# First loads in longer runs, first queries transposed by TensorE, and items moved by a step, in an attention block followed by two feed-forward layers

### Which function is being tuned?

```python
a = exp(phi - max(phi, axis=2)); a = a / (sum(a, axis=2) + 1e-9)
k_m = einsum('bhsm,bhsd->bhmd', a, k)
v_m = einsum('bhsm,bhsd->bhmd', a, v)
scores = matmul(q, k_m.T) / sqrt(64)
attn = exp(scores - max(scores)); attn = attn / (sum(attn) + 1e-9)
x = matmul(attn, v_m)                    # to (4608, 512)
h = x @ moe_w_in;   x = where(h > 0, h, exp(min(h, 0)) - 1) @ moe_w_out
h = x @ moe2_w_in;  out = (h * clip(h + 3, 0, 6) / 6) @ moe2_w_out
```

### Which lines change?

The first two groups' values are loaded densely, in one transfer each with runs of 6 x 64 floats instead of four transfers with runs of 64 floats; the sums of their exponentials come from a reduce on VectorE and a product with a column of ones (first_memory). The queries of the first half are loaded as rows by two transfers, one for each queue, instead of 16 transfers with runs of 32 floats, transposed by 24 matmuls with the identity (first_queries), and copied to qT by VectorE and ScalarE. In the sync queue the load of the third block of w_in goes ahead of the keys and values of group 2, the second block of w_out ahead of the fourth of w_in, and the second queries no longer wait for qT_made. In the first half items 2 and 3 go from steps 1 and 4 to steps 4 and 8; in every odd half item 0 goes from step 9 to step 8.

```diff
+        q_first = place("q_first", [2, MAC, CH // 2, DH], F32, a_first)
...
+        q_first_d = q.rearrange("b (i gi) (n p j) d -> p b gi n i (j d)", gi=2, n=2, j=CH // 2)
...
         def items_in(u, parity):
             if isinstance(u, int) and u == 0:
-                return {1: 2, 4: 3}
+                return {4: 2, 8: 3}
...
-            return {9: 0, 12: 1, 15: 2} if parity else {1: 3}
+            return {8: 0, 12: 1, 15: 2} if parity else {1: 3}
...
+            def first_memory(g, t):
+
+                pe.wait_ge(a_exp_made, g + 1)
+                pe.wait_ge(t.kv_loaded, 32)
+                for j in range(CH):
+                    for h in range(MAC):
+                        lm = slice(h * M, (h + 1) * M)
+                        nc.tensor.matmul(t.ps_kv[lm], t.rows[0:ROWS, h, j], keys_values(t, h, j, True),
+                                         start=(j == 0), stop=(j == CH - 1))
+                pe.wait_ge(first_sums_made, g + 1)
+                nc.tensor.matmul(t.ps_a_sum, t.row_max, one[0:ROWS], start=True, stop=True).then_inc(kv_done, 1)
+
+            def first_queries():
+
+                pe.wait_ge(q_first_loaded, 32)
+                for i in range(MAC):
+                    for j in range(CH // 2):
+                        for gi in range(2):
+                            rows = slice(gi * DH, (gi + 1) * DH)
+                            mm = nc.tensor.matmul(ps[rows, q_bank(i), j * ROWS:(j + 1) * ROWS], q_first[0:ROWS, gi, i, j],
+                                                  ident[0:ROWS, 0:ROWS], start=True, stop=True)
+                    mm.then_inc(q_first_done, 1)
...
             def item_banks(u, f):
...
-                elif f == 9:
+                elif f == 8:
                     pe.wait_ge(kvT_made, g + 1)
...
                 elif f == 1:
-                    pe.wait_ge(w1_lo_made, 2 * item_index(u, 0, items_in(u, 0)[f]))
+                    pe.wait_ge(w1_lo_made, 2 * (2 * u + 3))
...
-            for stage in MEMORY:
+            for stage in (S_MAX, S_SUB):
                 memory(0, stage, A)
                 memory(1, stage, B_)
+            first_queries()
+            pe.wait_ge(zeros_ready, ZEROS)
+            first_memory(0, A)
+            first_memory(1, B_)
+            memory(0, S_KMT, A)
+            memory(1, S_KMT, B_)
...
             act.dma_start(B_.rows[0:ROWS], phi_d[:, 0, 1]).then_inc(B_.phi_loaded, 16)
+            act.dma_start(q_first[0:ROWS, 1], q_first_d[:, 0, 1, 0]).then_inc(q_first_loaded, 16)
             act.dma_start(B_.k[0:ROWS], k_d[:, 0, 1]).then_inc(B_.kv_loaded, 16)
-            for h in range(MAC):
-                act.dma_start(B_.v[0:ROWS, h, :, 0:DH], v_d[:, 0, 1, h]).then_inc(B_.kv_loaded, 16)
+            act.dma_start(B_.v_first[0:ROWS], v_d[:, 0, 1]).then_inc(B_.kv_loaded, 16)
...
-            for stage in MEMORY:
-                memory(0, stage, A, 0)
-                memory(1, stage, B_, 1)
+            memory(0, S_SUB, A, 0)
+            memory(1, S_SUB, B_, 1)
+            for i in range(2, 4):
+                act.wait_ge(q_first_done, i + 1)
+                dst, src = q_columns(i)
+                op = nc.scalar.copy(dst, src)
+            op.then_inc(qT_made, 1)
...
             for stage in MEMORY:
                 if stage == S_KV:
+                    for g, t in enumerate((A, B_)):
+                        dve.wait_ge(a_exp_made, g + 1)
+                        nc.vector.tensor_reduce(t.row_max.rearrange("p (h m) -> p h m", m=M),
+                                                t.rows[0:ROWS].rearrange("p h j m -> p h m j"), AX.X, ALU.add)\
+                            .then_inc(first_sums_made, 1)
+                    for i in range(2):
+                        dve.wait_ge(q_first_done, i + 1)
+                        dst, src = q_columns(i)
+                        op = nc.vector.tensor_copy(dst, src)
+                    op.then_inc(qT_made, 1)
...
             sp.dma_start(A.rows[0:ROWS], phi_d[:, 0, 0]).then_inc(A.phi_loaded, 16)
+            sp.dma_start(q_first[0:ROWS, 0], q_first_d[:, 0, 0, 0]).then_inc(q_first_loaded, 16)
             sp.dma_start(A.k[0:ROWS], k_d[:, 0, 0]).then_inc(A.kv_loaded, 16)
-            for h in range(MAC):
-                sp.dma_start(A.v[0:ROWS, h, :, 0:DH], v_d[:, 0, 0, h]).then_inc(A.kv_loaded, 16)
-            load_q(0, 0)
+            sp.dma_start(A.v_first[0:ROWS], v_d[:, 0, 0]).then_inc(A.kv_loaded, 16)
             load_in(0, 0, w1_in_loaded[0])
             load_in(1, 0, w1_in_loaded[1])
             load_out(0, 0)
             sp.wait_ge(kv_done, 1)
-            load_memory(1, 0)
+            sp.dma_start(A.rows[0:ROWS], phi_d[:, 1, 0]).then_inc(A.phi_loaded, 16)
             load_in(2, 0, w1_in_loaded[2])
+            load_keys_values(1, 0)
+            load_out(1, 0)
             load_in(3, 0, w1_in_loaded[3])
-            sp.wait_ge(qT_made, 2)
             load_q(0, 1)
-            for i in range(1, 4):
+            for i in range(2, 4):
                 load_out(i, 0)
             loads_behind(0, 1, 1)
```

More of the change, by code:

```diff
@@ L88, in build @@
         a_kv, a_q = 0, KV_BYTES
-        assert a_q + 2 * Q_BYTES <= W
+        a_first = a_q + 2 * Q_BYTES
+        assert a_first + 2 * MAC * CH // 2 * DH * 4 <= W
         at = 4 * W
@@ L131, in attention_set @@
             t.k_end = t.kv[:, MAC * CH * DH:K_WORDS]
+            t.v_first = t.kv[:, K_WORDS:K_WORDS + MAC * CH * DH].rearrange("p (h j d) -> p h j d", h=MAC, j=CH)
             t.v = t.kv[:, K_WORDS:K_WORDS + MAC * CH * VW].rearrange("p (h j d) -> p h j d", h=MAC, j=CH)
@@ L165, in build @@
         one_half = ctx.enter_context(nc.sbuf_tensor("one_half", [P, 1], F32))
+        one = ctx.enter_context(nc.sbuf_tensor("one", [P, 1], F32))
         ps = ctx.enter_context(nc.psum_tensor("ps", [P, 8, BANK], F32))
@@ L169, in build @@
         zeros_ready, ones_made = sem("zeros_ready"), sem("ones_made")
+        q_first_loaded, q_first_done = sem("q_first_loaded"), sem("q_first_done")
+        first_sums_made = sem("first_sums_made")
         w1_in_loaded = [sem(f"w1_in_loaded{i}") for i in range(FB)]
@@ L212, in build, with q_bank, q_columns, keys_values @@
         p_flat = p_sq[:].rearrange("p j m -> p (j m)")
-        def keys_values(t, h, j):
+        def q_bank(i):
+            return (HID, HID + 1, ACC + 2, ACC + 3)[i]
+        def q_columns(i):
+            return (qT[:, i].rearrange("p (r j) -> p j r", j=CH // 2),
+                    ps[:, q_bank(i), 0:HALF].rearrange("p (j r) -> p j r", j=CH // 2))
+        def keys_values(t, h, j, first=False):
             i = h * CH + j
+            if first:
+                return t.kv[0:ROWS, i * DH:i * DH + 2 * K_WORDS].rearrange("p (k c) -> p k c", k=2)[:, :, 0:DH]
             apart = K_WORDS + i
@@ L291, in memory @@
                     pe.wait_ge(a_exp_made, g + 1)
-                    pe.wait_ge(ones_made, 2)
-                    pe.wait_ge(t.kv_loaded, 16 * (1 + MAC) * nth_load(g))
+                    pe.wait_ge(ones_made, 1)
+                    pe.wait_ge(t.kv_loaded, 32 + 16 * (1 + MAC) * (g - 1))
                     for j in range(CH):
@@ L568, in _ @@
             act.dma_start(B_.rows[0:ROWS], phi_d[:, 0, 1]).then_inc(B_.phi_loaded, 16)
+            act.dma_start(q_first[0:ROWS, 1], q_first_d[:, 0, 1, 0]).then_inc(q_first_loaded, 16)
             act.dma_start(B_.k[0:ROWS], k_d[:, 0, 1]).then_inc(B_.kv_loaded, 16)
-            for h in range(MAC):
-                act.dma_start(B_.v[0:ROWS, h, :, 0:DH], v_d[:, 0, 1, h]).then_inc(B_.kv_loaded, 16)
+            act.dma_start(B_.v_first[0:ROWS], v_d[:, 0, 1]).then_inc(B_.kv_loaded, 16)
             act.wait_ge(zeros_ready, 1)
             nc.scalar.activation(g1[0][:, 0:1], one_half[:, 0:1], ACT.Exp)
-            for stage in MEMORY:
-                memory(0, stage, A, 0)
-                memory(1, stage, B_, 1)
+            memory(0, S_SUB, A, 0)
[5 more added lines that the diff above has]
+            op.then_inc(qT_made, 1)
+            memory(0, S_KMT, A, 0)
+            memory(1, S_KMT, B_, 1)
             softmax(0, S_EXP, 0)
@@ L624, in softmax @@
                     pairs = slice(0, 2) if stage == S_Q0 else slice(2, 4)
-                    dve.wait_ge(q_loaded[int(stage == S_Q1)], 128 * (v + 1))
-                    if stage == S_Q0 and beyond(v):
+                    dve.wait_ge(q_loaded[int(stage == S_Q1)], 128 * v)
+                    if stage == S_Q0:
                         dve.wait_ge(scores_done, v)
@@ L734, in _ @@
                 memory(1, stage, B_, 1)
-            for stage in SOFTMAX[:-1]:
+            for stage in (S_SCORES, S_NORM):
                 softmax(0, stage, 0)
@@ L772, in normalise, with ones @@
                 nc.gpsimd.tensor_tensor(p_sq[:], p_sq[:], by_square(p_inv), ALU.mult).then_inc(p_ready, 1)
-            def ones(t):
-                nc.gpsimd.memset(t.k_end[:], 0.0)
-                nc.gpsimd.memset(t.v[0:ROWS, :, :, DH:VW], 1.0).then_inc(ones_made, 1)
+            def ones():
```

(9 more changed lines are left out.)

### What does the profiler show before the change?

The page is one execution under the profiler, slowest core; times in us unless marked ns, Lnnn a source line. Parts: engine busy times, 40 slices in busy tenths (PEclk is TensorE's granted clock), DMA queues, the critical chain, the costliest instruction groups (busy, mean ns, idle before and its releaser), DMA issues.

```text
span 1537.0 us, 24660 instructions
## 1 busy us (share of the span) xinstructions
PE 1499.0 (98%) x9680; PEld 1306.2 (85%) x9680; DVE 660.1 (43%) x1180; ACT 623.5 (41%) x1284; POOL 126.1 (8%) x85
## 2 busy tenths in 40 slices
PE   3999999999999999999999999999999999999999
PEld 2889989889998989999988888888888888888887
DVE  4456565555656556555432222323232222323222
ACT  2655555555555555566632222222222222222222
POOL 0310000000000000003730000101010010101000
PEclk8899999999999999999999999999999999999999
DMA  9732233333222333141300101010100101010000
GB/s 230 190 63 51 52 62 55 71 71 66 59 53 47 61 70 71 28 155 47 126 1 3 53 0 55 1 55 0 55 0 0 55 0 55 0 55 0 27 0 27
DMA packets 155060, 79.49 MB, mean 52 GB/s; under 512 B 117072, under 2 KB 137552, under 8 KB 154960
## 3 DMA queue, kind: packets, MB, share of 16 engines
q1 hardware_dynamic: 151792, 76.67, 19.8%
q10 hardware_dynamic: 3168, 1.47, 0.5%
HBM read 59.24 MB, written 18.87 MB: 51 GB/s over the span
## 4 chain that ended last, share of the span: by engine, by line
PE 90%; ACT 3%; DVE 3%; SPq 2%; issue 1%; DMA 0%; POOL 0%; ACTq 0%; DVEq 0%
PE ps L270 30%; PE ps L272 29%; PE ps L271 29%; PE ps L329 1%; PE ps L297 1%; DVE g L675 1%; ACT g L513 1%; ACT g L511 1%; SPq L829 1%; PE ps L318 1%; SPq L842 1%; DVE w_lo L664 1%; DVE g_lo L682 1%; ACT g_hi L519 0%; DMA w_in_raw<-in_moe_w_in 0%
## 5 line engine op out<-in xcount | busy, mean ns | idle before, releaser
L270 PE MATMUL ps<-g_hi,w_out_lo 128*128 128x288 f32 x1024 | 313.6, 306 | 1.4 <-POOL w_out_lo L761 0.8
L271 PE MATMUL ps<-g_lo,w_out_hi 128*128 128x288 f32 x1024 | 301.9, 295 | 0.0
L272 PE MATMUL ps<-g_hi,w_out_hi 128*128 128x288 f32 x1024 | 301.8, 295 | 0.0
L688 DVE SCALAR_TENSOR_TENSOR g<-g,ps 128x512 f32<-128x512 f32 x144 | 99.1, 688 | 450.6 <-ACT g L525 450.6
L525 ACT ACTIVATE g<-ps,one_half 128x512 f32<-128x512 f32 x144 | 99.3, 690 | 465.7 <-PE ps L272 465.7
L270 PEld LDWEIGHTS ps<-g_hi,w_out_lo 128*128 128x128 f32 x1024 | 192.4, 188 | 38.8 <-issue 24.3
L270 PE MATMUL ps<-x_hi,w_in_lo 128*128 128x512 f32 x576 | 224.1, 389 | 0.0
L271 PE MATMUL ps<-x_lo,w_in_hi 128*128 128x512 f32 x576 | 224.1, 389 | 0.0
L272 PE MATMUL ps<-x_hi,w_in_hi 128*128 128x512 f32 x576 | 224.1, 389 | 0.0
L271 PE MATMUL ps<-w_out_lo,g_hi 128*128 128x512 f32 x576 | 224.1, 389 | 0.0
L270 PE MATMUL ps<-w_out_hi,g_lo 128*128 128x512 f32 x576 | 224.1, 389 | 0.0
(11 more groups left out here) (90 smaller groups left out, 1774.9 us busy)
## 6 DMA issues: line engine op xcount, KB each, us to landing
q_sq<-in_q SPq DMA_DIRECT2D x256, 36.0 KB, 1.9
layer_out<-y_sb SPq DMA_DIRECT2D x16, 576.0 KB, 3.0
x_raw<-layer_out SPq DMA_DIRECT2D x9, 1024.0 KB, 6.9
kv<-in_k SPq DMA_DIRECT2D x15, 576.0 KB, 5.5
kv<-in_v SPq DMA_DIRECT2D x60, 144.0 KB, 5.5
w_in_raw<-in_moe_w_in SPq DMA_DIRECT2D x8, 1024.0 KB, 8.1
w_out_raw<-in_moe_w_out SPq DMA_DIRECT2D x8, 1024.0 KB, 5.9
out<-out_sb SPq DMA_DIRECT2D x8, 1024.0 KB, 5.2
```

The costliest lines, as they stand in the source:

```text
L270: nc.tensor.matmul(dst, a_lo, b_hi, start=first, stop=False)
L271: nc.tensor.matmul(dst, a_hi, b_lo, start=False, stop=False)
L272: return nc.tensor.matmul(dst, a_hi, b_hi, start=False, stop=last)
L688: nc.vector.scalar_tensor_tensor(g, g, 1.0, hid(f, BLOCK), ALU.min, ALU.mult).then_inc(turn_over, 1)
```

### How fast was the old version?

| | |
|---|---|
| time, median of 3 | 1538.38 us (1538.25 to 1538.83) |
| the profiled execution's own time | 1538.7 us |
| its span | 1537.0 us |
| TensorE matmuls busy | 1499.0 us (98% of the span) |
| VectorE busy | 660.1 us (43%) |
| ScalarE busy | 623.5 us (41%) |
| GpSimd busy | 126.1 us (8%) |
| mean granted TensorE clock | 0.992 of full speed |
| chain that ended last | TensorE 90%, ScalarE 3%, VectorE 3%, sync queue 2%, issue 1% |
| TensorE idle where it waited for VectorE's w1_lo, 60 to 760 us | 6.2 us |

### What was expected?

TensorE was taken to set the end almost everywhere; start 3.5, w_in wait 5.3, clock and small idle 2.5 and odd halves 5.5 us sum to 16.8 us saved, so 1521.5 us, range 1516 to 1529 us.

### Faster or slower?

Change in run time: -0.53%.

| | before | after |
|---|---|---|
| time, median of 5 | 1538.38 us (1538.16 to 1541.08) | 1530.95 us (1529.93 to 1531.31) |
| the profiled execution's own time | 1538.7 us | 1529.93 us |
| its span | 1537.0 us | 1528.2 us |
| TensorE matmuls busy | 1499.0 us | 1501.4 us |
| VectorE, ScalarE, GpSimd busy | 660.1, 623.5, 126.1 us | 661.9, 624.1, 126.1 us |

The ratio is 0.9947, with a 95% interval of 0.9932 to 0.9961: faster by 0.5%, 7.4 us by the medians and 8.8 us by the two profiled executions. The forecast was 1521.5 us, with a range of 1516 to 1529 us; the time lies above the range.

The account below looks back on a forecast made before the run.

Parts of the forecast that it names:

- the start: Before the first half: values one to two us earlier, no query wait, first half near 29 us; 3.5 us saved.
- the term for w_in and the clock: First half: the 5.32 us wait for w_in's third block goes whole; clock and small idle add 2.5 us.
- the wait for queries: At the start, ahead of the first scores: TensorE's 1.4 us wait for the queries was to go.
- the added reduces and copies on VectorE: At the start: VectorE's extra work for values and queries was to fit under the loads.
- The wait for w_in: First half: TensorE's 5.32 us wait for w_in's third block was to go whole.
- The small idle: Behind the w_in wait in the first half: about 1 us of small TensorE idle was to come back.
- The reason given for the wait's going: w_in's third block is issued ahead of keys and values and needed three steps later, so its 5.32 us wait goes.
- The odd halves: Item at step 8 instead of 9 removes most of the scores' wait at step 10: 5.5 us.
- a row that holds something else as well: Profile row for the odd halves: TensorE waits 6.2 us in 8 places for w1_lo, read as step 10's scores.
- The other side: First half: late w_out and second queries stall VectorE and ScalarE, clock falls, time near 1545 us; at most 3 us expected.

### Why was the prediction wrong?

**The main cause.** The change gained 7.4 us and not 16.8 us above all because its new loading and transposing of the first queries delays the very values it was to bring earlier. Between the two profiled executions the gain is 8.8 us, 8.0 us less than forecast: 5.7 us of that are the start, where 3.5 us were to be gained and 2.2 us were lost, and 2.3 us the term for w_in and the clock. The first half started at 34.68 us, 2.16 us later than the 32.52 us before, where the forecast had it near 29 us. The change without its part for first values and queries, with all its reordering kept, took 1527.3 us (a gain of 11.3 us), and the change with the old queries alone took 1527.6 us against 1530.95 us for the whole.

**The step that failed: the start.** The prediction said that the values come one to two microseconds earlier, that the wait for queries goes, and that 3.5 us are saved. It counted the transfers and the lengths of runs, but not the order of bytes. Before, the 16 small query transfers stood behind the values in the queue, and the first weights behind those; the change puts 0.59 MB of queries ahead of keys and values, although the scores that need them come 8.5 us after the sums that need the values (25.14 and 16.61 us). The sums started at 16.61 us; with the old queries behind the dense values they started at 13.32 us, and the first half at 31.66 us. With the new query transfers kept and only put behind the values, the values had landed by 14.21 us, when the sums started; the time was 1530.2 us all the same, as the 4.11 us of TensorE's query transposes then lay between the memory and the scores. It was not the weights: held back until the values had landed, they left the sums at 16.59 us and the span at 1528.0 us. By bytes alone, 0.59 MB at the 267 GB/s of that stretch is 2.2 us of the 3.3 us between 13.32 and 16.61 us; what makes up the other 1.1 us is not settled.

**The 3.5 us were too much also without this fault.** Dense values alone do come one to two microseconds earlier, as predicted: behind them, with the old queries, the sums started at 13.32 and 13.47 us in two kernels, against 14.88 to 15.34 us in five kernels with the old values. But the first half then started at 31.66 and 31.33 us, against 31.68 to 32.54 us. Most of the lead was lost behind the sums: in the first of the two TensorE had the products with ones to do, waited 0.74 us for the queries, and 1.54 us for w_in, which stood behind the 16 query transfers. By the medians (1527.6 and 1526.4 us, against 1527.3 us with the old values) no gain of the dense values is clear of the spread.

Shorter runs do move fewer bytes. With the old values (runs of 64 floats, 256 B) and the new queries the traffic ran at 209 GB/s where it was 267 GB/s with the dense ones, and the sums started at 17.48 us, 0.9 us later. The Trainium skill (DMA: Bandwidth & Descriptors, Specifications) gives 512 B as the least transfer for line rate. The trace agrees that runs below it are slower (209 against 267 GB/s). Above it the rate was not the same everywhere either: runs of 1536 B moved 267 GB/s, the weights in rows of 2 KB 387 GB/s just after; as the weights also go to 128 partitions and not to 96, no run here shows that the length is the cause of this difference.

**A cost that was passed over.** The prediction said that the added reduces and copies on VectorE fit under the loads. They did. But the row sums also became two products with a column of ones on TensorE, one behind each group's values, each 0.59 us long with idle before it. They lie on the path: issued ahead of the values' sums, they let the first half start 1.2 us earlier, and the kernel took 1528.8 us; 0.7 us of the 1.2 us were left at the second layer. The wait for queries before was 1.41 us; the later landing of the values (1.27 us) and these products (1.2 us) together cost more.

**The wait for w_in went whole, but brought less behind it.** The prediction added 5.3 us for the wait, 1.5 us for the clock and 1 us of small idle, 7.8 us; the trace shows 5.47 us. The wait of 5.32 us is gone. The clock gave what was forecast: the same products of the first half were busy for 44.27 us before and 42.78 us after, 1.5 us less, as they stood 0.24 us apart for 4.6 us (from 34.7 to 39.3 us) and before for about 8.7 us (from 32.5 to 34.8 us and from 40.3 to 46.7 us). The small idle is what was mis-sized: instead of falling by 1 us, TensorE's other idle in the first half grew from 2.0 to 3.4 us. Of that 0.89 us is a wait for VectorE's g_lo at 40.67 us, which the kernel before does not have, and the wait for the softmax's rows was 0.59 us instead of 0.26 us. So the term was oversized by 2.3 us.

The reason given for the wait's going was half right. In the changed kernel the order of loads alone does it: with the items back at their old steps there was still no wait for w_in, and the time was 1531.4 us. In the kernel with old values and queries the order alone left 3.4 us of it, and the items' later step removed the rest, for 0.3 us more of gain. In both pairs of traces the later step made the first half 1.7 us shorter, of which the medians show 0.5 and 0.3 us; how much it is worth stays open between these. The later step in the old order was worth nothing clear (1531.8 us against 1532.3 us without it): ScalarE then waited 4.6 us for the next block of w_out.

**What was right, and partly by luck.** The odd halves were forecast at 5.5 us and gave 5.45 us in the trace. Moved alone, this one item gave 6.2 us, most of what the whole change gave. The mechanism is right: the scores in step 10 stood behind the low part of an item computed in step 9 in the same banks. The size was read from a row that holds something else as well. Of its 8 waits, 6.2 us in all, six were this one, 0.61 us each or 3.6 us; a seventh of 0.63 us had been put down to issue. The other two, 1.1 and 1.5 us, have another place, ahead of the first product of the seventh and of the eleventh half, and stayed, as 1.6 and 1.1 us. What made up for them is that an undisturbed odd half became 0.87 us shorter (45.92 to 45.05 us) and not 0.61 us; the traces do not say where the other 0.26 us were.

**The other side** that the prediction named, late w_out and second queries in the first half, did not happen: from step 3 to step 7 both kernels took 14.38 us.

In a sum, by medians against the kernel before: the odd halves' item 6.2 us; with the order of loads 11.0 us; with the first half's items 11.3 us; with the new first values and queries, which is the whole change, 7.4 us. The best kernel of the study keeps the old queries and the dense values and issues each row-sum product ahead of its values: 1526.4 us, a gain of 12.1 us, which is 0.8 us more than with the old values and not clear of the spread. What is left of the disagreement between the profiled pair (8.8 us) and the medians (7.4 us) is the spread of single runs, 1.4 us in the kernel after.

### What carries over to other kernels?

At a start that waits for loads, write the list of bytes in the order in which they are issued beside the list of times at which they are needed; a transfer made more efficient but moved ahead of an urgent one can cost more than it saves. Change such parts one by one: here one item moved by one step was worth 6.2 us of 7.4, and a part that made 4 transfers out of the 24 of first values and queries cost 3.9 us by the medians and 2.6 us in the trace. Before a row of summed waits is made a term of a forecast, look at each of its waits in the timeline: two of the eight here had another place than the other six. When work is put off to wait less for a load, look for the next load in the queue, which may take over the wait.

### What did the runs show of the hardware?

TensorE's products with 288 columns stood 0.24 us apart after an idle stretch also where the record has the granted clock at 1.00. In the kernel with the old queries and dense values, after it had stood idle for 2.85 us, this went on from 31.66 us to about 36.0 us, and only then did they stand 0.13 to 0.16 us apart. Its stretches (duration first, granted clock the third number from the end) and some of its rows:

```profile
31.60:33.00 1.40, 1.34 (x6) 1.37 (x7) 1.11 (x2) 0.00 (x0) 0.00 (x0) 1.00 1.05 384
```

```profile
31.71 0.45 PE L290 MATMUL ps<-pT_lo,w_hi 128*128 128x288 f32 x1
31.95 0.45 PE L291 MATMUL ps<-pT_hi,w_hi 128*128 128x288 f32 x1
32.19 0.45 PE L289 MATMUL ps<-pT_hi,w_lo 128*128 128x288 f32 x1
```

The second fence is of the fastest kernel, whose record also has 1.00 from 30 to 40 us; its products are 0.24 us apart as well. In the kernel after the clock's record is 0.50 (1.2 GHz) over 34.6 to 39 us and the products stand at the same 0.24 us; later, at 1.00, they stand 0.13 us apart. So in these traces the distance of products is a surer sign of the clock than the record. The Trainium skill (TensorE: Matmul & The Clock Gate, Seeing it yourself) warns that the clock's trace events can be unreliable; these rows agree.

Sixteen query transfers of 36 KB, issued behind a 1 MB block, held the sync queue for 18.85 us; behind the dense values only it was 15.15 us, and 12.0 us in the kernel before, where they stood behind the values in short runs.
